# Score products of a fused attention and expert kernel: own PSUM places and a new order of the round

**Profiler page.** How to read it: one execution, slowest core, us unless ns; L and a number is a source line. 1 busy time by engine, 2 the same in 40 slices (tenths; PEclk the granted TensorE clock), 3 DMA queues, 4 the chain that set the end, 5 groups by cost and what they waited for, 6 DMA issues and landing times.

```text
span 293.9 us, 6552 instructions
## 1 busy us (share of the span) xinstructions
PE 284.6 (97%) x2469; PEld 240.5 (82%) x2469; DVE 205.6 (70%) x548; ACT 153.4 (52%) x345; POOL 136.2 (46%) x156
## 2 busy tenths in 40 slices
PE   7998999999999999999999999999999999999992
PEld 6665677667667989987899999989898989899971
DVE  5998888978968358698788467884687655666140
ACT  1897768769688342654555135344635454650010
POOL 5878997999989400092577000201331133300014
PEclk9999999999999999999999999999999999999998
DMA  7998798873628700000000063973302400967803
GB/s 164 153 217 221 157 198 204 225 123 129 186 51 221 234 16 0 2 2 0 2 0 2 1 101 62 336 249 52 60 11 36 75 12 1 326 248 265 308 3 91
DMA packets 79415, 34.87 MB, mean 119 GB/s; under 512 B 70884, under 2 KB 70892, under 8 KB 78868
## 3 DMA queue, kind: packets, MB, share of 16 engines
q1 hardware_dynamic: 76676, 33.14, 44.1%
q10 hardware_dynamic: 2416, 0.59, 1.0%
q0 software_dynamic: 288, 0.67, 0.8%
HBM read 28.46 MB, written 6.01 MB: 117 GB/s over the span
## 4 chain that ended last, share of the span: by engine, by line
PE 93%; ACT 2%; DVE 1%; issue 1%; POOL 1%; POOLq 0%; DVEq 0%
PE bank_a L1911 18%; PE bank_b L1911 18%; PE bank_out L1868 5%; PE bank_b L1972 5%; PE bank_pt L1972 5%; PE bank_pt L1823 4%; PE bank_b L1771 3%; PE bank_a L1771 3%; PE bank_b L2176 2%; PE bank_a L2176 2%; PE bank_a L2186 2%; PE bank_b L2186 2%; PE bank_out L1944 2%; PE bank_out L1865 1%; PE bank_b L1766 1%; PE bank_pt L1827 1%
## 5 line engine op out<-in xcount | busy, mean ns | idle before, releaser
L752 POOL TENSOR_SCALAR prob<-prob,rl,gate_loc 128x512 f32<-128x512 f32 (+3 forms) x64 | 41.4, 663 | 7.2 <-DVE rl L1280 6.9
L1911 PE MATMUL bank_a<-x_hi,win_hi 128*128 128x288 f32 (+2 forms) x128 | 39.2, 307 | 0.0
L1911 PE MATMUL bank_b<-x_hi,win_hi 128*128 128x288 f32 (+2 forms) x128 | 38.4, 300 | 0.0
L1911 PE MATMUL bank_b<-x_hi,win_lo 128*128 128x288 f32 (+2 forms) x128 | 37.9, 296 | 0.0
L1911 PE MATMUL bank_a<-x_hi,win_lo 128*128 128x288 f32 (+2 forms) x128 | 37.8, 296 | 0.0
L1911 PE MATMUL bank_b<-x_lo,win_hi 128*128 128x288 f32 (+2 forms) x128 | 37.7, 295 | 0.0
L1911 PE MATMUL bank_a<-x_lo,win_hi 128*128 128x288 f32 (+2 forms) x128 | 37.7, 295 | 0.0
L1020 ACT ACTIVATE g_raw<-bank_a,biases 128x576 f32<-128x576 f32 (+2 forms) x16 | 11.9, 742 | 48.2 <-DVE sq L1366 48.2
L945 ACT ACTIVATE prob<-prob,negmax 128x512 f32<-128x512 f32 (+3 forms) x64 | 35.0, 550 | 0.0
L781 POOL TENSOR_TENSOR x_lo<-xT,x_hi 128x1152 fp32r<-128x1152 f32 (+2 forms) x4 | 10.7, 2665 | 50.8 <-ACT x_hi L964 50.8
L1373 DVE TENSOR_TENSOR g_raw<-g_raw,sq 128x576 f32<-128x576 f32 (+2 forms) x32 | 30.7, 958 | 1.0 <-ACT sq L1021 0.8
(11 more groups left out here) (331 smaller groups left out, 761.3 us busy)
## 6 DMA issues: line engine op xcount, KB each, us to landing
w_sb<-in_moe_w_dram SPq DMA_DIRECT2D x6, 2048.0 KB, 11.6
win_raw<-in_moe_w_in_dram SPq DMA_DIRECT2D x4, 1024.0 KB, 6.0
wout<-in_moe_w_out_dram SPq DMA_DIRECT2D x4, 1024.0 KB, 5.7
out_dram<-zero_row SPq DMA_DIRECT2D x8, 288.0 KB
x_d<-x_rows SPq DMA_DIRECT2D x32, 72.0 KB, 2.1
v_sb<-in_v_dram SPq DMA_DIRECT2D x16, 128.0 KB, 2.6
qn<-in_q_dram SPq DMA_DIRECT2D x24, 72.0 KB, 5.5
kn<-in_k_dram SPq DMA_DIRECT2D x24, 72.0 KB, 3.2
```

Source lines behind the costliest of these rows:

```text
L752: pool.tensor_scalar(prob[u][:, h, :], prob[u][:, h, :], rl[:, c:c + 1], gate_loc[:, 2 * j + h:2 * j + h + 1], ALU.mult, ALU.mult).then_in ...
L1911: last = pe.matmul(h_bank(d, WIDTHS[c])[:, t, :], w[:, m, f:f + P], x_part(x, c)[:, m, :], start=(m == 0 and n == 0), stop=(m == KT - 1 an ...
```

**Old kernel.**

| what | value |
|---|---|
| median of 3 runs | 296.09 us (295.91 to 296.73) |
| the profiled execution | 295.59 us |
| its span | 293.9 us |
| granted clock of TensorE | 0.996 of full |

**Computes.**

```python
# q, k, v: (2, 8, 576, 64) float32; M_prev: (2, 8, 64, 64); z_prev: (2, 8, 64); beta: (8)
scores = scale * np.matmul(q, k.transpose(0, 1, 3, 2))
scores = np.where(causal, -1000000000.0, scores)
scores = scores - scores.max(-1, keepdims=True)
a = np.exp(scores)
a /= a.sum(-1, keepdims=True) + 1e-09
local = np.matmul(a, v)
q_p = phi(q)                                   # elu(q) + 1
mem_ret = np.einsum('bhsd,bhde->bhse', q_p, M_prev)
mem_norm = np.einsum('bhsd,bhd->bhs', q_p, z_prev)[..., None] + 1e-06
attn = g * mem_ret / mem_norm + (1 - g) * local   # g = sigmoid(beta)
# then: x (1152 x 512) @ w_in (512 x 2048), activation, @ w_out, routing, expert layer
```

**Patch.** The scores of a round now have fixed places: group 3 in `bank_a`, groups 2 and 0 in `bank_b`, group 1 in `bank_out`, and the tail in `bank_a` after group 3. TensorE makes groups 3, 2, 0 and 1 behind each other and then turns the probabilities, with group 1's portion ahead of group 2's. VectorE takes the maxima in the order 3, 1, 2, 0, tail, puts `row_factor` ahead of group 0's, and turns the next q and k after `scale_memory`. ScalarE and GpSimd follow the new order; ScalarE copies the portion of group 1, VectorE both of group 2. The memory products always go to `bank_b`. The memory term is added just before portion 6 is turned, and the products with v wait for portion 5 only at their last group of keys.

```diff
--- before.py
+++ after.py
@@ -419,7 +419,7 @@
         m3 = m_prev.rearrange("b h d e -> (b h) d e")
         z3 = z_prev.rearrange("b h d -> (b h) d")
 
-        COLS = ((6, 7), (4, 5), (2, 3), (0, 1), (8, 8))
+        COLS = ((6, 7), (2, 3), (4, 5), (0, 1), (8, 8))
         NMX = 9
         NPT = 7
         NPA = 3
@@ -437,11 +437,15 @@
 
         def pt_tiles(j, g):
 
-            return bank_pt[pt_index(j, g) % 2][:, 0:(4 - g // 2) * P].rearrange("p (c w) -> p c w", w=P)
+            return bank_pt[pt_index(j, g) % 2][:, 0:(4 if g < 2 else 3) * P].rearrange("p (c w) -> p c w", w=P)
+
+        def both_turned(c, q0, n):
+
+            return probT[:, :, q0:q0 + NFULL * KSTEP].rearrange("p h (c w) -> p h c w", w=KSTEP)[:, :, 0:c, 0:n]
 
         def mem_bank(i):
 
-            return (bank_out if i == 0 else pair_banks(i)[0])[:, 0:NT * MSTEP].rearrange("p (t w) -> p t w", w=MSTEP)[:, :, 0:2 * MW].rearrange(
+            return bank_b[:, 0:NT * MSTEP].rearrange("p (t w) -> p t w", w=MSTEP)[:, :, 0:2 * MW].rearrange(
                 "p t (h w) -> p t h w", w=MW)
 
         def chunks(eng, body):
@@ -676,18 +680,10 @@
         total_ps, sum_ps = bank_pt[1][0:E, 0:1], bank_pt[1][0:1, 8:11]
         LG_AT, HOT_AT = (NR + 1) * E, (2 * NR + 1) * E
 
-        def pair_banks(i):
-
-            return (bank_a, bank_b) if i % 2 == 0 else (bank_b, bank_a)
-
-        def s_bank(i, u):
-
-            return pair_banks(i)[1 if u in (2, 4) else 0]
-
-        def s_part(i, u, h):
-
-            at = 2 * P if u == 0 else 0
-            return s_bank(i, u)[:, 512 * h + at:512 * h + at + (u + 1) * P]
+        def s_part(u, h):
+
+            bank, at = ((bank_b, 512 * h + 3 * P), (bank_out, 512 * h), (bank_b, 512 * h), (bank_a, 512 * h))[u]
+            return bank[:, at:at + (u + 1) * P]
 
         k_banks = (None, bank_pt[0], bank_pt[1])
 
@@ -747,7 +743,7 @@
             def scale_prob(j, u, h):
 
                 c = COLS[u][h]
-                pool.wait_ge(s_rl, 2 * j + (1 if u in (2, 3) else 2))
+                pool.wait_ge(s_rl, 2 * j + (1 if u in (1, 3) else 2))
                 if u < NFULL:
                     pool.tensor_scalar(prob[u][:, h, :], prob[u][:, h, :], rl[:, c:c + 1],
                                        gate_loc[:, 2 * j + h:2 * j + h + 1], ALU.mult, ALU.mult).then_inc(s_ps, 1)
@@ -801,8 +797,8 @@
             pool.tensor_tensor(qpT[0][:, 0:S], qpT[0][:, 0:S], qpT[1][:, 0:S], ALU.add).then_inc(s_phi, 1)
             for r in range(NPAIR + 1):
                 if r > 0:
-                    scale_prob(r - 1, 1, 0)
-                    scale_prob(r - 1, 1, 1)
+                    scale_prob(r - 1, 2, 0)
+                    scale_prob(r - 1, 2, 1)
                     scale_prob(r - 1, 0, 0)
                     scale_prob(r - 1, 0, 1)
                     scale_prob(r - 1, 4, 0)
@@ -817,8 +813,8 @@
                 if r < NPAIR:
                     scale_prob(r, 3, 0)
                     scale_prob(r, 3, 1)
-                    scale_prob(r, 2, 0)
-                    scale_prob(r, 2, 1)
+                    scale_prob(r, 1, 0)
+                    scale_prob(r, 1, 1)
 
             def all_slots():
 
@@ -934,7 +930,11 @@
                 act.wait_ge(s_pt, pt_index(j, g) + 1)
                 if g == 0 and j > 0:
                     act.wait_ge(s_pv, j)
-                act.activation(turned(3 - g // 2, g % 2), pt_tiles(j, g), ACT.Copy).then_inc(s_pta, 1)
+                if g < 2:
+                    dst, src = turned(3, g), pt_tiles(j, g)
+                else:
+                    dst, src = both_turned(2, P, P), bank_pt[pt_index(j, g) % 2][:, :].rearrange("p (h c w) -> p h c w", h=2, w=P)
+                act.activation(dst, src, ACT.Copy).then_inc(s_pta, 1)
 
             def exp_s(i, u):
 
@@ -975,28 +975,31 @@
             exp_q(0)
 
             for r in range(NPAIR + 1):
-                if r > 1:
-                    copy_x(r - 2)
                 if r == 1:
                     exp_s(0, 4)
                     guard_sums(0, 1)
                 if r > 0:
-                    for g in range(NPA):
-                        copy_pt(r - 1, g)
+                    copy_pt(r - 1, 0)
+                    copy_pt(r - 1, 1)
+                if r > 1:
+                    copy_x(r - 2)
                 if r == NPAIR - 2:
                     x_hi_part(0)
                 if r < NPAIR:
                     exp_s(r, 3)
+                if r > 0:
+                    copy_pt(r - 1, 2)
+                if r < NPAIR:
+                    if r == 0:
+                        act.wait_ge(s_const, 2)
+                    exp_s(r, 1)
+                    guard_sums(r, 0)
                     if r == 1:
                         below_zero(1)
                         exp_q(1)
                     exp_s(r, 2)
                     if 0 < r < NPAIR - 1:
                         below_zero(r + 1)
-                    if r == 0:
-                        act.wait_ge(s_const, 2)
-                    guard_sums(r, 0)
-                    exp_s(r, 1)
                     exp_s(r, 0)
                     if 0 < r < NPAIR - 1:
                         exp_q(r + 1)
@@ -1202,7 +1205,7 @@
             def copy_k(n):
 
                 dve.wait_ge(s_kt, n + 1)
-                dve.tensor_copy(kT[n][:, :], (bank_out, bank_a)[n][:, 0:S]).then_inc(s_ke, 1)
+                dve.tensor_copy(kT[n][:, :], bank_out[:, 0:S]).then_inc(s_ke, 1)
 
             def turn_q(n):
 
@@ -1218,23 +1221,19 @@
                 dve.wait_ge(s_s, 4 * (n - 1))
                 dve.transpose(kT[n % 2][:, :], kn[n % 2][:, :]).then_inc(s_ke, 1)
 
-            def row_max(i, u):
-
-                dve.wait_ge(s_s, 4 * i + (3, 3, 2, 1, 4)[u])
-                for h in range(1 if u == 4 else 2):
+            def row_max(i, u, heads=(0, 1)):
+
+                dve.wait_ge(s_s, 4 * i + (2, 3, 2, 1, 4)[u])
+                for h in heads:
                     c = COLS[u][h]
                     if i > 0:
-                        dve.wait_ge(s_pt, pt_index(i - 1, (5, 4, 2 + h, h, 6)[u]) + 1)
+                        dve.wait_ge(s_pt, pt_index(i - 1, (5, 2, 3 + h, h, 6)[u]) + 1)
                     if u == 4:
-                        p, scores, mask = prob[u][:, :], s_bank(i, u)[:, 0:S], tailmask[:, :]
+                        p, scores, mask = prob[u][:, :], bank_a[:, 0:S], tailmask[:, :]
                     else:
-                        p, scores, mask = prob[u][:, h, :], s_part(i, u, h), maskw[:, (NFULL - 1 - u) * P:NFULL * P]
+                        p, scores, mask = prob[u][:, h, :], s_part(u, h), maskw[:, (NFULL - 1 - u) * P:NFULL * P]
                     dve.tensor_tensor_reduce(out=p, in0=scores, in1=mask, scale=-SCALE, scalar=3.0e38, op0=ALU.add, op1=ALU.min,
                                              accum_out=negmax[:, c:c + 1]).then_inc(s_mx, 1)
-
-            def both_turned(c, q0, n):
-
-                return probT[:, :, q0:q0 + NFULL * KSTEP].rearrange("p h (c w) -> p h c w", w=KSTEP)[:, :, 0:c, 0:n]
 
             def copy_pt(j, g):
 
@@ -1242,10 +1241,8 @@
                 dve.wait_ge(s_pt, pt_index(j, g) + 1)
                 if g == NPA and j > 0:
                     dve.wait_ge(s_pv, j)
-                if g < 4:
-                    last = dve.tensor_copy(turned(3 - g // 2, g % 2), pt_tiles(j, g))
-                elif g == 4:
-                    last = dve.tensor_copy(both_turned(2, P, P), src[:, :].rearrange("p (h c w) -> p h c w", h=2, w=P))
+                if g < 5:
+                    last = dve.tensor_copy(turned(2, g - 3), pt_tiles(j, g))
                 elif g == 5:
                     dve.tensor_copy(probT[:, :, 0:P], src[:, 0:2 * P].rearrange("p (h w) -> p h w", h=2))
                     last = dve.tensor_copy(probT[0:TAIL, :, NFULL * KSTEP + NFULL * P:NFULL * KSTEP + S],
@@ -1294,45 +1291,48 @@
             copy_z()
             gates()
             row_max(0, 3)
+            row_max(0, 1)
             row_max(0, 2)
-            row_max(0, 1)
+            row_factor(0, 0)
             row_max(0, 0)
-            row_factor(0, 0)
             copy_q(1)
             copy_k(1)
             dve.wait_ge(s_tail, 3)
-            row_max(0, 4)
+            row_max(0, 4, (0,))
             scale_memory(0)
 
             for r in range(1, NPAIR + 1):
                 j = r - 1
-                if 1 < r < NPAIR - 1:
-                    turn_q(r + 1)
-                    turn_k(r + 1)
                 if r == 1:
                     row_factor(0, 1)
                 if r > 1:
                     scale_memory(r - 1)
+                if 1 < r < NPAIR - 1:
+                    turn_q(r + 1)
                 if r < NPAIR:
                     row_max(r, 3)
+                    if r == 1:
+                        turn_q(2)
+                    elif r < NPAIR - 1:
+                        turn_k(r + 1)
+                    row_max(r, 1)
                 copy_pt(j, 3)
                 if r < NPAIR:
-                    row_max(r, 2)
```

(59 more changed lines are left out.)

**Forecast.** The prediction took TensorE to bound a settled round (11.57 us, PE always busy), so only waits and joints could be gained. Terms of -1.34, +1.0 and -0.6 summed to -0.9 us: 295.2 us, range 293.6 to 297.0.

**After the run.** The edit saved 1.1% of the run time.

The changed kernel takes 292.89 us (median of 6 runs, 292.49 to 293.53) where the kernel before takes 296.76 us beside it; the ratio is 0.989 (95% interval 0.9875 to 0.9904), which is 3.3 us, between 2.8 and 3.7; these two medians alone would give 3.9. The profiled execution has a span of 290.4 us after 293.9.

What follows compares the result with a forecast made beforehand.

Steps and rivals of the forecast that it cites:

- wait for qblk: Round at 14.25: tail scores come earlier, qblk 0.2 us later, so PE waits and 0.8 us of turnings follow behind: +1.0 us.
- joints of the scores: Six settled rounds: scores of rows 0 to 255 no longer wait for two maxima, 0.1 us a round: -0.6 us.
- memory term's wait: Round at 26.11: scores of rows 256 to 383 no longer wait 1.34 us for VectorE's scaled memory term: -1.34 us.
- way to slower: PE waits 0.4 us for VectorE's last copy of turned probabilities in each of six rounds: 297.6 us; slower given 0.20.

**Why the time came out below the range.**

The kernel became 3.3 us faster, where 0.9 was forecast, for two main reasons of about equal size. One is the shape of TensorE's products: it changes twice less per round between products on 64 rows of its array (the scores) and on 128 rows (the turnings). With every listed wait left as it is, two such changes put back raised a settled round (one from the fourth on, where the pattern repeats) from 11.07 to 11.37 us and the time by 1.4 us; four put back, two more than the kernel before has, raised it to 11.84 and the time by 4.6. The other is that VectorE scales the memory term before it turns the next q and k: that order alone, in the kernel before, took the time from 296.44 to 294.22 us. The first was forecast far too small, the second nearly right.

All terms on one measure, the sum of the seven rounds with scores and turnings (82.69 us before, 79.55 after):

| term | forecast | measured | how |
|---|---|---|---|
| memory term ahead of the turnings of q and k | -1.34 | -1.73 | that order alone in the kernel before: 80.96 |
| tail scores wait for qblk | +1.0 | +1.50 | qblk made first in the changed kernel: 78.05 |
| joints of the scores: two changes of rows less | -0.6 for all joints | -1.87 | two put back: 79.92 over 78.05 |
| the rest | in the -0.6 | -1.04 | what is left of the sum of -3.14 |

Each row is one traced execution against another; the medians of the same runs give 2.2, 1.2 and 1.4 us for the first three. The terms are not independent: the order on VectorE was worth 1.73 us in the kernel before and 3.28 in the changed one. The rest is about 0.1 us in each of the last five rounds and 0.56 in the second and third together; for those two no run says where it comes from.

**The memory term's wait: right, a little small.** In the third round the scores of group 2 waited 1.34 us for VectorE. With the old order of VectorE put back in the changed kernel the wait was 1.35 us again and the time 296.1 us, the whole gain gone. What the forecast missed is that the order also cost in settled rounds, where no wait of PE is listed: the memory term came just as PE needed it, so the weight load could not go ahead. That was 0.11 us a round (11.57 to 11.46 with the order alone), and 0.52 us once the rest of the round was faster (11.07 to 11.59), of which 0.25 is a listed wait.

**The wait for qblk: right, but 0.5 us too small.** The tail scores come earlier in the new weave than qblk, the operand that GpSimd makes for them, in the second round only; PE waits 1.31 us. With qblk made first the kernel took 291.65 us. The forecast had qblk ready 0.2 us later than before; it was ready 0.81 later (20.19 for 19.38), of which 0.31 is the later start of the round.

**The joints of the scores: the step that failed.** The forecast counted only waits there. It took one row, 0.17 us in which a weight load of the scores waited for a maximum, called part of it hidden, and put 0.1 us a round in six rounds. But the same 0.17 us stands ahead of such loads where no wait is named: for the same scores in the third round of the kernel before (at 31.20, `[0.17 <-issue]`), and for group 3's scores in the changed kernel (at 50.67), both behind turnings. So that row was a sign of the change of rows, and not of the maximum. The 0.50 us of a settled round are 0.30 for two changes of rows less, 0.11 for the earlier memory term, and about 0.1 for the tail scores. These used to start right behind the last of group 2's maxima with an unhidden load (0.96 us for their 512 columns) and now take 0.86, since they no longer wait for those maxima. The kernel before with VectorE's new order bears this out in one round: there the maxima were done a little earlier for PE, the load started 0.11 us ahead, and the columns took 0.86 as well. So a wait for maxima did go, as the forecast said, but at the tail and not at the scores of rows 0 to 255, and it was a third of what the two changes of rows gave.

**Why the page hid it.** PE is shown as 100% busy in both rounds. The starts tell more than the busy time: before, six turnings between scores took 0.80 us from their start to that of the next group (53.54 to 54.34); after, seven took 0.82 (53.03 to 53.85). The Trainium skill, in "TensorEngine Tiling (Array Packing)" under Key Properties, says that changing the tiling mode, not just the tile, drains TensorE. The runs agree in that each change costs time, 0.15 us (two more changes) to 0.19 us (four more); what happens inside the array they do not show, and the page gives no figure.

**The forecast's way to slower did not come.** It feared that PE would wait for VectorE's last copy of turned probabilities. The copy does end later, 0.77 us ahead of its products where it was 1.56 (and 0.34 us ahead of their first weight load), but no settled round waits for it. In the second round a weight load does, in both kernels alike, with 0.87 us idle before and 0.67 after.

**What to carry to other kernels.**

On a bound TensorE count the changes between array shapes in a round, and put products of one shape behind each other, if PSUM has places for them; give each change the price that a run with one more of them shows. Compare starts of groups between two weaves, not busy time. A result that arrives exactly when it is needed still costs (0.11 us a round here), because the weight load behind it can't go ahead: the producer's order should give such results a little room.

**What the runs showed of the hardware.**

- A change between 64-row and 128-row products costs 0.15 to 0.19 us of TensorE at the full granted clock (11.07, 11.37 and 11.84 us for zero, two and four more in a round). It shows as a weight load that starts with its product and not 0.11 us ahead; a semaphore met just in time gives the same sign (0.85 us for group 2's scores in place of 0.74), so the sign alone does not tell the two apart.
- It is the rows that count, not the kind of work: with four changes put back, the tail scores (128 rows) right behind group 1's scores (64 rows) had an unhidden load and took 0.96 us for 512 columns; behind turnings (128 rows), with their maxima long done, they took 0.86.
- Small 64-row products are cheap within their own kind and dear alone, each time taken from its start to the start of what follows: groups 2 and 0 together took 0.87 us (51.63 to 52.50); with turnings between them group 2 took 0.74 us and group 0 took 0.42.
